# Gate product of a token router on four column groups, with part of the token turns inside the last head pair of attention

## The diff under test

- `gate_sb` has 32 columns for each feature block, cleared by GpSimd before the nine are loaded. The product of feature block d goes to PSUM partitions 32d to 32d+31, each with start and stop of its own, so the four blocks are no longer summed in PSUM.
- The logits are turned in full 128 x 128 transposes, and VectorE sums the four blocks with a reduction out of PSUM into `lg`, which now lies in SBUF.
- The gate has four groups, of 4, 4, 2 and 2 tiles, instead of three of 4. ScalarE copies three of the four results, VectorE the last.
- Tiles 0 to 3 are turned in steps 8 to 11 of the last head pair, with ScalarE's copy ahead of that step's exponentials; the turns after attention wait for their own block and no longer for all of them. `xt` is laid out by tile, ScalarE copies all tiles but 8 and 10.

```diff
+        EARLY_X = {8: 0, 9: 1, 10: 2, 11: 3}
+        X_BY_DVE = (8, 10)
+        X_BY_ACT = tuple(j for j in range(NT) if j not in X_BY_DVE)
+        GATE_TILES = ((0, 1, 2, 3), (4, 5, 6, 7), (8, 9), (10, 11))
...
         def gate_bank(g):
-            return (bank_a[:, 0, :], bank_a[:, 1, :], bank_c[:, 0, :])[g]
+            return (bank_a[:, 0, :], bank_a[:, 1, :], bank_a[:, 0, :], bank_t[:, 0, :])[g]
...
+            def set_xt(j):
+                act.wait_ge(x_turned, j + 1)
+                nc.scalar.activation(xt[:, j, :, :], x_bank(j).rearrange("p (d t) -> p d t", d=DK), ACT.Copy).then_inc(xt_set[0], 1)
+
             def windowed_heads(hp):
                 for s in range(PAIRS):
                     cols = win_cols(s % QT)
+                    if hp == HP - 1 and s in EARLY_X:
+                        set_xt(EARLY_X[s])
...
-            act.wait_ge(block_done, HP * BLOCKS)
-            for j in range(0, NT, 2):
-                act.wait_ge(x_turned, j + 1)
-                nc.scalar.activation(xt[:, :, j * P:(j + 1) * P], x_bank(j).rearrange("p (d t) -> p d t", d=DK), ACT.Copy).then_inc(xt_set[0], 1)
+            def set_lgt(g):
+                act.wait_ge(gate_done, g + 1)
+                nc.scalar.activation(lgt_cols(g), gate_bank(g)[:, 0:len(GATE_TILES[g]) * P], ACT.Copy).then_inc(lgt_set, 1)
+
+            for j in X_BY_ACT:
+                if j >= len(EARLY_X):
+                    set_xt(j)
+                if j == 7:
+                    set_lgt(0)
+            set_lgt(1)
+            set_lgt(2)
...
-            for j in range(1, NT, 2):
+            for j in X_BY_DVE:
                 dve.wait_ge(x_turned, j + 1)
-                nc.vector.tensor_copy(xt[:, :, j * P:(j + 1) * P], x_bank(j).rearrange("p (d t) -> p d t", d=DK)).then_inc(xt_set[1], 1)
-            for g in range(NT // 4):
-                dve.wait_ge(gate_done, g + 1)
-                nc.vector.tensor_copy(lgt[0:LOGITS, g * D:(g + 1) * D], gate_bank(g)[0:LOGITS, :]).then_inc(lgt_set, 1)
+                nc.vector.tensor_copy(xt[:, j, :, :], x_bank(j).rearrange("p (d t) -> p d t", d=DK)).then_inc(xt_set[1], 1)
...
+            def sum_logits(g):
+                dve.wait_ge(lg_turned, g + 1)
+                tiles = GATE_TILES[g]
+                parts = lg_bank(g)[:, 0:len(tiles) * P].rearrange("p (j d e) -> p j d e", j=len(tiles), d=DK)[:, :, :, 0:LOGITS].rearrange("p j d e -> p j e d")
+                nc.vector.tensor_reduce(out=lg[:, tiles[0]:tiles[-1] + 1, :], in_=parts, op=ALU.add, axis=AX_X).then_inc(logits_done, 1)
+
+            sum_logits(0)
+            dve.wait_ge(gate_done, 4)
+            nc.vector.tensor_copy(lgt_cols(3), gate_bank(3)[:, 0:2 * P]).then_inc(rest_set, 1)
+            for g in range(1, 4):
+                sum_logits(g)
...
+            def turn_x(j):
+                pe.wait_ge(block_done, (HP - 1) * BLOCKS + j // CH + 1)
+                if x_before(j) is not None:
+                    xt_ready(x_before(j))
+                for d in range(DK):
+                    last = nc.tensor.transpose(x_bank(j)[:, d * P:(d + 1) * P], x_tok[:, j, d * P:(d + 1) * P], ident[:, :])
+                last.then_inc(x_turned, 1)
+
             def window_pass():
...
+                        if hp == HP - 1 and s in EARLY_X:
+                            if EARLY_X[s] == 0:
+                                pe.wait_ge(qk_t_set, HP * (4 * B))
+                            turn_x(EARLY_X[s])
...
-            pe.wait_ge(block_done, HP * BLOCKS)
+            def gate(g):
+
+                tiles = GATE_TILES[g]
+                for j in tiles:
+                    xt_ready(j)
+                if g == 2:
+                    pe.wait_ge(lgt_set, 1)
+                for d in range(DK):
+                    last = mm(gate_bank(g)[d * G:(d + 1) * G, 0:len(tiles) * P], gate_sb[:, d, :], xt[:, tiles[0]:tiles[-1] + 1, d, :], start=True, stop=True)
+                last.then_inc(gate_done, 1)
...
+            pe.wait_ge(scores_biased, HP * UNITS)
+            for j in range(len(EARLY_X), 2 * CH + 2):
+                turn_x(j)
             pe.wait_ge(small_in, 64)
...
+            gate(0)
+            for j in range(2 * CH + 2, NT):
                 turn_x(j)
-                if j >= 4 and j % 4 == 3:
-                    gate(j // 4 - 1)
-            gate(NT // 4 - 1)
-            for g in range(NT // 4):
-                last = turn_logits(g)
-            last.then_inc(logits_done, 1)
+            gate(1)
+            gate(2)
+            turn_logits(0)
+            gate(3)
+            turn_logits(1)
+            turn_logits(2)
+            turn_logits(3)
```

More of the change, by code:

```diff
@@ L86, in attention_moe_mix @@
         mix_w = sb("mix_w", [P, SLOT_W + WR_W])
-        gate_sb = sb("gate_sb", [P, DK, LOGITS])
+        gate_sb = sb("gate_sb", [P, DK, G])
         mu_sb = sb("mu_sb", [P, 2, DK])
@@ L143, in attention_moe_mix @@
         used[0] = 0
-        xt = part(DK, NT * P)
+        xt = part(NT, DK, P)
+        assert used[0] == 2 * B * S + 2 * B * QT * P
         lgt = part(NT * P)
-        lg = bank_c[:, 1, 0:NT * LOGITS].rearrange("p (j e) -> p j e", j=NT)
+        lg = part(NT, LOGITS)
         r_max = part(NT)
@@ L322, in attention_moe_mix @@
         xt_set = [sem(f"xt_set{s}") for s in range(2)]
+        gate_cleared = sem("gate_cleared")
         gate_done = sem("gate_done")
         lgt_set = sem("lgt_set")
+        rest_set = sem("rest_set")
+        lg_turned = sem("lg_turned")
         logits_done = sem("logits_done")
@@ L455, in attention_moe_mix, with x_before, lg_bank, lgt_cols @@
         TURN_NEXT = {7: 0, 8: 1, 9: 2, 10: 3}
+        EARLY_X = {8: 0, 9: 1, 10: 2, 11: 3}
+        X_BY_DVE = (8, 10)
+        X_BY_ACT = tuple(j for j in range(NT) if j not in X_BY_DVE)
+        GATE_TILES = ((0, 1, 2, 3), (4, 5, 6, 7), (8, 9), (10, 11))
         def x_bank(j):
-            return (bank_t, bank_b)[j // 2 % 2][:, j % 2, :]
-        def gate_bank(g):
-            return (bank_a[:, 0, :], bank_a[:, 1, :], bank_c[:, 0, :])[g]
+            if j < 5:
+                return bank_t[:, 0, :]
+            return (bank_t[:, 1, :], bank_b[:, 0, :], bank_b[:, 1, :], bank_t[:, 0, :])[(j - 5) % 4]
+        def x_before(j):
+            return j - 1 if 1 <= j < 5 else {8: 4, 9: 5, 10: 6, 11: 7}.get(j)
+        def gate_bank(g):
+            return (bank_a[:, 0, :], bank_a[:, 1, :], bank_a[:, 0, :], bank_t[:, 0, :])[g]
+        def lg_bank(g):
+            return (bank_c[:, 0, :], bank_c[:, 1, :], bank_b[:, 1, :], bank_t[:, 1, :])[g]
+        def lgt_cols(g):
+            return lgt[:, GATE_TILES[g][0] * P:(GATE_TILES[g][-1] + 1) * P]
         def r_bank(m):
@@ L622, in _ @@
             pool.dma_start(x_rows[0:1, :], zeros[0:1, :]).then_inc(x_stored, 16)
+            nc.gpsimd.memset(gate_sb[:, :, :], 0.0).then_inc(gate_cleared, 1)
+            pool.wait_ge(gate_cleared, 1)
             pool.dma_start(gate_sb[:, :, 0:E], w_gate.rearrange("(c p) e -> p c e", p=P)).then_inc(small_in, 16)
@@ L834, in _ @@
                 dense_pair(HP - 1, True)
-            act.wait_ge(block_done, HP * BLOCKS)
-            for j in range(0, NT, 2):
-                act.wait_ge(x_turned, j + 1)
-                nc.scalar.activation(xt[:, :, j * P:(j + 1) * P], x_bank(j).rearrange("p (d t) -> p d t", d=DK), ACT.Copy).then_inc(xt_set[0], 1)
+                for s in sorted(EARLY_X):
+                    set_xt(EARLY_X[s])
+            def set_lgt(g):
[8 more added lines that the diff above has]
+            set_lgt(2)
             act.wait_ge(ls_set, 1)
@@ L1112, in row @@
                 return a.rearrange("p (o e) -> p o e", o=1).to_broadcast([P, NT, E])
-            for j in range(1, NT, 2):
+            for j in X_BY_DVE:
                 dve.wait_ge(x_turned, j + 1)
-                nc.vector.tensor_copy(xt[:, :, j * P:(j + 1) * P], x_bank(j).rearrange("p (d t) -> p d t", d=DK)).then_inc(xt_set[1], 1)
-            for g in range(NT // 4):
-                dve.wait_ge(gate_done, g + 1)
-                nc.vector.tensor_copy(lgt[0:LOGITS, g * D:(g + 1) * D], gate_bank(g)[0:LOGITS, :]).then_inc(lgt_set, 1)
+                nc.vector.tensor_copy(xt[:, j, :, :], x_bank(j).rearrange("p (d t) -> p d t", d=DK)).then_inc(xt_set[1], 1)
             ahead(nc.vector.memset(rows_e[0:NT, :], 0.0))
             ahead(nc.vector.memset(carry[0:1, :], 0.0))
-            dve.wait_ge(logits_done, 1)
+            def sum_logits(g):
[8 more added lines that the diff above has]
+                sum_logits(g)
+            dve.wait_ge(logits_done, 4)
             dve.wait_ge(iotas_done, 23)
@@ L1448, in values, with xt_ready @@
                 last.then_inc(pv_done, 2)
+            def xt_ready(j):
+                order = X_BY_DVE if j in X_BY_DVE else X_BY_ACT
+                pe.wait_ge(xt_set[j in X_BY_DVE], order.index(j) + 1)
+            def turn_x(j):
[5 more added lines that the diff above has]
+                last.then_inc(x_turned, 1)
             def window_pass():
@@ L1499, in _ @@
```

(31 more changed lines are left out.)

## The computation

```python
a = a / (np.sum(a, axis=-1, keepdims=True) + 1e-09)
return np.matmul(a, v).astype(np.float32)                # attention: x, in (B, S, 512)
...
logits = np.einsum('bsd,de->bse', x, w_gate)             # 512 -> 8
local_gate = 1.0 / (1.0 + np.exp(-np.einsum('bsd,de->bse', x, w_local).squeeze(-1)))   # 512 -> 1
...
fresh_e = int(np.argmax(logits[b, s]))
if s == 0 or local_gate[b, s] < 0.5:
    e = fresh_e
else:
    e = prev_e if prev_e >= 0 else fresh_e
...
h = np.maximum(x[b, s] @ w1[e], 0.0)
out[b, s] = p[e] * (h @ w2[e])
```

## Where the time went without the edit

| what | value |
|---|---|
| median of 3 runs | 570.39 us (570.0 to 571.77) |
| the profiled execution's own time | 569.01 us |
| its span in the profile | 567.3 us |
| granted TensorE clock, mean | 0.966 of full |
| busy: TensorE matmul, VectorE, ScalarE, GpSimd | 93%, 60%, 45%, 34% |
| chain that ended last: TensorE, VectorE, ScalarE, issue | 71%, 13%, 6%, 5% |

### Its profile

One profiled execution on the slowest core, in us unless ns is written; L12 is line 12 of the kernel. 1 busy time (PEld: TensorE's weight loads), 2 busy tenths in 40 slices (PEclk: granted clock), 3 DMA queues, 4 the chain that ended last, 5 costly groups with the idle time before them and its releaser, 6 DMA issues.

```text
span 567.3 us, 9186 instructions
## 1 busy us (share of the span) xinstructions
PE 527.6 (93%) x2890; PEld 437.0 (77%) x2891; DVE 341.8 (60%) x632; ACT 255.9 (45%) x540; POOL 195.0 (34%) x215
## 2 busy tenths in 40 slices
PE   8799999979469999999989989977999999999997
PEld 7588888873357888787867867865988988988986
DVE  3377767853785122847585684188438738738781
ACT  4466676531043224654663773287443343343420
POOL 6136004320041122645464563270414414414400
PEclk9799999989768999999999999997999999999999
DMA  9978556960028111738387588120100300300101
GB/s 165 246 185 184 110 108 169 323 247 1 0 82 291 37 54 39 277 138 294 135 305 275 165 321 294 37 94 18 58 1 0 111 0 0 111 0 1 57 0 55
DMA packets 71859, 70.72 MB, mean 125 GB/s; under 512 B 51008, under 2 KB 51024, under 8 KB 71824
## 3 DMA queue, kind: packets, MB, share of 16 engines
q1 hardware_dynamic: 66016, 54.80, 32.6%
q0 software_dynamic: 3824, 12.35, 6.1%
q10 hardware_dynamic: 1984, 3.15, 1.7%
HBM read 58.74 MB, written 11.54 MB: 124 GB/s over the span
## 4 chain that ended last, share of the span: by engine, by line
PE 71%; DVE 13%; ACT 6%; issue 5%; SPq 2%; DMA 1%; DVEq 1%; ACTq 0%
DVE w_lo L1228 7%; PE bank_a L1560 7%; PE bank_a L1562 7%; PE bank_a L1561 7%; PE bank_c L1560 5%; PE bank_c L1561 5%; PE bank_c L1562 5%; PE bank_b L1433 4%; PE bank_b L1561 4%; PE bank_b L1560 4%; PE bank_b L1562 4%; PE bank_c L1447 4%; ACT w_hi L849 4%; PE bank_c L1446 3%; PE bank_t L1423 2%
## 5 line engine op out<-in xcount | busy, mean ns | idle before, releaser
L1228 DVE TENSOR_TENSOR w_lo<-mix_w,w_hi 128x1024 fp32r<-128x1024 f32 x50 | 80.9, 1661 | 2.6 <-ACT w_hi L849 2.6
L849 ACT ACTIVATE w_hi<-mix_w 128x1024 fp32r<-128x1024 f32 x64 | 64.7, 1054 | 28.9 <-DVEq L1221 21.1
L784 ACT ACTIVATE region<-region,neg_max 128x256 f32<-128x256 f32 (+1 forms) x96 | 46.3, 483 | 34.0 <-DVE neg_max L1018 33.9
L1560 PE MATMUL bank_a<-w_hi,xe_hi 128*128 128x512 f32 x128 | 52.8, 413 | 3.1 <-DVE xe_lo L1232 3.1
L1560 PE MATMUL bank_c<-w_hi,hid_hi 128*128 128x512 f32 x128 | 53.1, 415 | 2.7 <-DVE hid_lo L1245 2.7
L1562 PE MATMUL bank_a<-w_hi,xe_lo 128*128 128x512 f32 x128 | 51.2, 400 | 0.0
L1561 PE MATMUL bank_a<-w_lo,xe_hi 128*128 128x512 f32 x128 | 51.2, 400 | 0.0
L1562 PE MATMUL bank_c<-w_hi,hid_lo 128*128 128x512 f32 x128 | 50.4, 394 | 0.0
L1561 PE MATMUL bank_c<-w_lo,hid_hi 128*128 128x512 f32 x128 | 50.4, 393 | 0.0
L1042 DVE COPY region<-bank_b 128x512 f32<-128x512 f32 (+1 forms) x48 | 31.0, 645 | 31.8 <-PE bank_b L1433 29.9
L749 POOL TENSOR_TENSOR region<-region 128x384 f32<-128x384 f32 x32 | 28.1, 882 | 61.9 <-ACT region L936 55.4
(11 more groups left out here) (284 smaller groups left out, 1266.3 us busy)
## 6 DMA issues: line engine op xcount, KB each, us to landing
mix_w<-in_moe_w SPq DMA_DIRECT2D x64, 512.0 KB, 5.3
region<-in_q SPq DMA_DIRECT2D x16, 192.0 KB, 3.7
region<-in_k SPq DMA_DIRECT2D x16, 192.0 KB, 4.2
region<-in_v SPq DMA_DIRECT2D x16, 192.0 KB, 2.9
x_rows<-x_tok POOLq DMA_DIRECT2D x4, 768.0 KB, 5.9
out<-region SPq DMA_DIRECT2D x12, 256.0 KB, 2.0
region<-y_tokens ACTq DMA_DIRECT2D x9, 256.0 KB, 2.9
mix_w<-in_moe_w_k SPq DMA_DIRECT2D x4, 512.0 KB, 4.9
```

The costliest lines, as they stand in the source:

```text
L784: nc.scalar.activation(src, src, ACT.Exp, bias=neg_max[:, c:c + 1], scale=-1.0, accum_out=row_sum[:, c:c + 1]).then_inc(probs_ready, 1)
L849: nc.scalar.activation(w_hi[s][:, piece(n)], raw[:, piece(n)], ACT.Copy).then_inc(w_hi_split, 1)
L1228: tt(w_lo[s][:, piece(n)], raw[:, piece(n)], w_hi[s][:, piece(n)], ALU.subtract).then_inc(w_split[n], 1)
L1560: mm(out, lhs[0], rhs[0], start=first, stop=False)
```

## On the chip

The edit saved 1.5% of the run time.

The changed kernel takes 561.33 us (median of 4 runs, 559.42 to 563.88) against 570.19 us (569.49 to 571.77): ratio 0.9848, 95% interval 0.9805 to 0.9891. That is 8.9 us less, where 6.0 were forecast; the median lies 0.5 us under the stated range. The execution that was profiled took 563.88 us, the longest of the four; its span is 562.2 us.

What follows compares the result with a forecast made beforehand. TensorE and its waits bound the 20.9 us from attention's end to the logits. The new stretch, 13.4 us plus 2.1 in attention, makes 15.5; about 5.4 saved, rounded up to 6, gives 564.4 us, range 561.8 to 567.8.

Steps and rivals of the forecast that it cites:

- Main cause: Gates between attention and routing: four feature blocks run side by side on four column groups, 3.2 us instead of 10.8, saving 7.6.
- the experts "only start earlier": After the logits: the routing chain and then the experts only start earlier, and nothing later should absorb the gain.
- the work behind the last turn: After the four warm turns: gate 1 1.0 us, then half gates, logit turns, last copy and sums some 4.0 us.
- The start after attention stays slow: First token turns behind attention: the first two tiles took 1.94 us, so four tiles cost 3.9 us.
- Early turns: Last head pair: four of twelve turns move in, lengthening attention by about 2.1 us; some fill gaps of the draining window pass.
- forecast for the stretch: Last attention output to the logits: 13.4 us instead of 20.9, or 15.5 with the 2.1 added to attention.
- The way to be slower: Gates keep 10.8 us as column groups take turns; ScalarE's copies stall four steps half a microsecond each: about 574 us; slower 0.06.

## Afterwards

### Why the prediction was right in its way and wrong in its size

The forecast was 564.4 us, 6 us faster, with a range of 561.8 to 567.8; the kernel became 8.9 us faster (570.19 to 561.33 us, ratio 0.9848, 0.9805 to 0.9891). The main cause was foreseen and rightly sized. Three other terms of the sum left gain out: the experts (put at no change, 1.5 us shorter), the work behind the last token turn (put at 5.0 us, 3.98 measured) and the first four turns behind attention (put at 3.9 us, 3.58, 1.86 and 2.44 measured, as the clock fell earlier, not at all, or later).

- **Main cause: the four column groups work side by side. Right, and rightly sized.** It was forecast from two attention heads' matmuls, which the trace of before shows starting 0.01 us apart on different row groups, that the gate would take 3.2 us instead of 10.8. With the granted clock up it took 3.21 (rows of 1.07, 1.50 and 0.64 us); the first large gate alone 1.07 instead of 3.60 us, 3.4 times faster. With the same program but all four blocks on one column group, the gate rows took 11.68 us and the kernel 570.19 us, beside 561.48 for the changed kernel and 570.6 for the kernel before on the same chip. The Trainium skill gives "Up to 4×" for a small dimension of 32 or less ("TensorEngine Tiling (Array Packing)", "Theoretical Speedup"), here the 32 weight columns; the measured 3.4 agrees, for float32 operands in two passes.
- **Wrong step: the experts "only start earlier".** Their own length was put at no change, with no reason given; it fell by 1.5 us (203.03 to 201.50 us), in all three profiles of the changed kernel. The gate weights' buffer grew from 36 to 128 words a partition, and that moved the region behind it, which holds the second slot of expert weights, from byte 151840 of a partition (32 past a multiple of 64) to byte 152192 (a multiple of 64). The kernel before with nothing but this wider buffer has experts of 201.50 us and a ratio of 0.9963 (0.9946 to 0.998). This was a side effect of the change, in one line of it that I read over; 561.33 and 1.5 us together lie inside the range. Nothing later can be seen to have absorbed the gain, as was forecast.
- **Wrong step: the work behind the last turn was put at 5.0 us** (second gate 1.0, and 4.0 for the half gates, the turns of the logits, the last copy and the sums). It took 3.98 us in three profiles of the changed kernel (133.39 to 137.37, 128.82 to 132.80, and 130.27 to 134.25 with VectorE's small addition in attention left out). The 4.0 was one number, so which of its parts was too large stays open.
- **Wrong step: "The start after attention stays slow", 3.9 us for four tiles.** I took the half-speed turns of the one profile as a fixed cost of the place. In the first profile of the changed kernel the granted clock of the stretch was 0.74, a mix of 1.2 and 2.4 GHz, and four tiles took 3.58 us. In a second profile of the same program it was 1.00, all at the 2.4 GHz level, and they took 1.86 us (124.06 to 125.92). In a third, with only VectorE's small addition in attention left out, it was 0.86: two tiles ran at full clock, then it fell, and the four took 2.44. The engine had been idle for 2.4 to 2.7 us ahead of the turns in all three, and the clock of the last attention steps was 1.00, so neither says which it will be. The whole stretch from attention's end to the logits was 13.14, 10.14 and 11.91 us; 13.4 had been forecast. That the first of them comes so near is luck: its first gate, also at the low clock, took 1.9 us instead of the 1.0 forecast, and that made up for the 1.0 us too much behind the last turn.
- **Early turns: the cost was nearly right, the net not to be told from nothing.** Four tiles turned inside attention were to lengthen it by 2.1 us; its last steps grew by 1.75 (14.79 to 16.54 us). With all turns put behind attention the ratio to the kernel before was 0.9839 (0.981 to 0.9868), with them inside 0.9836 (0.9815 to 0.9858): behind attention the stretch was 14.62 us without them and 11.73 on average with them, and 1.1 us, the difference that attention's 1.75 leaves, is less than the clock alone moves it. With one column group, the early turns kept, the ratio was 0.9973, no better than the 0.9963 of the wider weight buffer alone.
- **The kernel before was read from one good profile.** Its stretch of 20.86 us had a clock of 0.92. In two profiles of kernels that are unchanged there (with the small addition left out; with the wider buffer) it was 21.92 and 21.64 us, both with a clock of 0.84. Three profiles of each kind average 21.47 and 11.73 us: 9.7 us less, where 7.5 had been forecast for the stretch.
- **The sum.** 9.7 us from the stretch and 1.5 from the experts, less 1.75 for the longer attention, is 9.5; 8.9 and 9.1 were measured. The rest is inside what single profiles differ by: the two stretches of the channel mix, too, were 195.9 us together in the profile of before and 199.5 in the second one of the change, where the clock fell to 0.81 in the first of the two and it took 18.40 us instead of 16.70.
- **The way to be slower** (column groups take turns on one stream of columns, and ScalarE's copies stall attention: 574 us) did not occur. With the blocks put back on one group the kernel only came back to 570.19 us, and attention's 1.75 us for four tiles leaves no room for a stall of half a microsecond in each of four steps beside the turns themselves.
- **A theory of mine that fell on the way:** that the excess was scatter from VectorE's small addition in attention, which waits for GpSimd's weight split (2.15 us instead of 0.17 in one place). Without that addition the two kernels took 561.33 and 570.95 us, as far apart as with it.

What stays open: what decides, from one execution to the next, whether and when the clock falls behind attention; and whether the multiple of 64 bytes is the condition or another property of the addresses, since only three were run (44672 and 152192 at the shorter pace, 151840 at the longer).

### What to carry to other kernels

A product with few output columns that is a sum over blocks can put the blocks on column groups of their own and sum afterwards: here the float32 gates, three of eight passes on one group, went from 10.8 us to 3.2 on four groups at full clock, and the sum on VectorE cost 0.2 to 0.3 us for each group. Take a slow clock out of a sum before moving it to the new kernel, or carry it as a range: the clock behind attention was worth up to 3 us here, between two executions of the same program. And when a buffer changes size, look at what lies behind it in memory: a move of 352 bytes was worth 1.5 us in a stage that the change never mentions.

### What the runs showed of the hardware that was not expected

- The start address of a matmul's streamed operand in SBUF set its pace: 512-column matmuls of the split expert weights followed each other every 0.234 us from a region that starts 32 bytes past a multiple of 64 (byte 151840), and every 0.228 us from one that starts on it (byte 152192), about 2.5% apart.
- The granted clock in the same stretch of the same program, behind 2.67 and 2.43 us of idle TensorE, was 0.74 in one execution and 1.00 in another, and the stretch 13.14 and 10.14 us.
- VectorE's addition of a 128x6 tile lasted 2.15 us instead of 0.17 while GpSimd subtracted. The reciprocal of the same tile was not held up: in the second profile of the changed kernel one took 0.19 us while such a subtraction ran.

```profile
42.50 2.40 POOL L657 TENSOR_TENSOR w_lo<-mix_w,w_hi 128x1024 fp32r<-128x1024 f32 x1
...
42.70 0.19 DVE L1068 RECIPROCAL row_rec<-row_rec 128x6 f32<-128x6 f32 x1
```
